# A fused attention and mixture-of-experts kernel: the opening's loads and stacks in another order, the second pair's rotation split between two engines, the router's norm and choice of experts in the last pair

## The diff under test

In the opening, the sines are loaded on SyncE's queue behind the first keys and no longer on ScalarE's behind the cosines, and the expert embedding and `tau` are loaded later, with the routing tables. The first pair's keys are stacked head by head: the second head's stack is issued once the queries are rotated too. VectorE, which had multiplied the second pair, now also adds up its sum (`rotated`); GpSimd splits the keys first and then the queries, and the keys' stacks are issued as soon as the keys are split. The embedding's norm (squares, sum on TensorE, root on ScalarE, Newton's step on VectorE) moves from the opening into the last pair's body, so the fold's constants are no longer scaled by it, and each token's logits are multiplied by it in `choose`. The sums over heads of the first twelve token tiles are made in the last pair as well, their choice right behind it, and only the last six tiles are chosen in `route`. Four operations and `SLOT` move behind the slots' one-hot matrices, with a semaphore of their own. The last fold takes the mixed tail ahead of the full rows. There are 12 matmuls on zeros ahead of the first scores in place of 18, behind the rotated queries rather than the root; 12 repeated transposes ahead of the first expert tile in place of 20; and the first multiplication of that tile waits for the high part of its tokens alone.

```diff
@@ -218,7 +218,7 @@
         acc_tail = [ps[:, CUT - MAIN // 2 - P:CUT - MAIN // 2], ps[:, CUT + MAIN // 2:CUT + MAIN // 2 + P]]
-        norm_ps = ps[:, 3072:3072 + E]
+        norm_ps = ps[:, 1600:1600 + E]
         total_ps = ps[:, 0:2 + E * T]
@@ -327,12 +327,12 @@
-            def stack_k(r, landed=None):
-                landed = landed or (stack_in[r], stack_in[r])
-                for u in range(2):
+            def stack_k(r, heads=range(2), landed=None):
+                for u in heads:
                     both = qk_split[u * DH:(u + 1) * DH, :, 1, :].bitcast(F32)
                     for half in range(2):
-                        sp.dma_start(k_st[r][u][half * DH:(half + 1) * DH, :, :].bitcast(F32), both).then_inc(landed[u], 16)
+                        sp.dma_start(k_st[r][u][half * DH:(half + 1) * DH, :, :].bitcast(F32),
+                                     both).then_inc(landed or stack_in[r], 16)
@@ -365,6 +365,7 @@
             sp.dma_start(raw[:, 1::2, :], qk[0, :, 1::2, :]).then_inc(first_k_in, 16)
+            sp.dma_start(sin_sb[:, 1, :], a["sin"]).then_inc(tables_in, 16)
             sp.dma_start(raw[:, 0::2, :], qk[0, :, 0::2, :]).then_inc(first_q_in, 16)
@@ -373,7 +374,10 @@
             sp.wait_ge(first_k_done, 1)
-            stack_k(0, (first_a, stack_in[0]))
+            stack_k(0, (0,), first_a)
+            sp.wait_ge(rope_done, 1)
+            stack_k(0, (1,))
             sp.dma_start(id_sb[:], a["ident"]).then_inc(consts_in, 16)
@@ -384,8 +388,10 @@
+            sp.wait_ge(second_k_done, 1)
+            stack_k(1)
             sp.wait_ge(rope_done, 2)
-            stack_k(1)
             stack_q(1)
@@ -395,6 +401,8 @@
             sp.dma_start(token[:], a["token"]).then_inc(route_in, 16)
+            sp.dma_start(emb_sb[:], a["emb_t"].rearrange("(c p) e -> p c e", p=P)).then_inc(route_in, 16)
+            sp.dma_start(tau_sb, a["tau"].partition_broadcast(P)).then_inc(route_in, 16)
@@ -473,7 +481,7 @@
             sp.wait_ge(x_stored, 16 * 2 * (B + 1))
-            sp.wait_ge(route_in, 16 * 2)
+            sp.wait_ge(route_in, 16 * 4)
             sp.wait_ge(zeroed, 16 * (MT - T))
@@ -501,19 +509,30 @@
-            def add_up(k, stacked, count, first=False):
+            def second_pair():
+                pool.wait_ge(mult_done, 2)
+                pool.wait_ge(first_a, STACKS // 2)
+                pool.wait_ge(stack_in[0], stacks_of(0, 1))
+                nc.gpsimd.tensor_tensor(hi[:, 1, :], by_cos[:, 1, :], by_sin[:, 1, :], ALU.add).then_inc(second_hi, 1)
+                pool.wait_ge(second_summed, 1)
+                pool.wait_ge(second_hi, 1)
+                nc.gpsimd.tensor_tensor(lo[:, 1, :], rotated[:, 1, :], hi[:, 1, :].bitcast(F32),
+                                        ALU.subtract).then_inc(second_k_done, 1)
+                nc.gpsimd.tensor_tensor(hi[:, 0, :], by_cos[:, 0, :], by_sin[:, 0, :], ALU.add).then_inc(hi_rope, 1)
+                pool.wait_ge(hi_rope, 1)
+                nc.gpsimd.tensor_tensor(lo[:, 0, :], rotated[:, 0, :], hi[:, 0, :].bitcast(F32),
+                                        ALU.subtract).then_inc(rope_done, 1)
+            def add_up(k, stacked, count):
...
-                if first:
-                    pool.wait_ge(first_a, STACKS // 2)
                 pool.wait_ge(stack_in[stacked], stacks_of(stacked, count))
...
-                if not first:
-                    pool.wait_ge(scores_ready, (k - 1) * TILES)
+                pool.wait_ge(scores_ready, (k - 1) * TILES)
                 pool.wait_ge(hi_rope, k)
@@ -526,13 +545,7 @@
             pool.wait_ge(cleared, 1)
-            add_up(1, 0, 1, first=True)
-            pool.wait_ge(consts_in, 16 * 6)
-            pool.wait_ge(emb_scale, 1)
-            by_emb = emb_n[:, 4, :].unsqueeze(1).to_broadcast([P, PB, E])
-            nc.gpsimd.tensor_tensor(fold_sb[:, :, 0:E], fold_sb[:, :, 0:E], by_emb, ALU.mult)
-            nc.gpsimd.tensor_tensor(fold_sb[:, :, FW:FP], fold_sb[:, :, FW:FP], by_emb, ALU.mult).then_inc(fold_scaled, 1)
+            second_pair()
             split_v(0, 0, first=True)
@@ -670,11 +683,23 @@
+            def router_norm():
+                pe.wait_ge(exp_done, PAIRS * TILES)
+                pe.wait_ge(sums_done, 1)
+                pe.wait_ge(emb_squared, 1)
+                for c in range(DC):
+                    last = nc.tensor.matmul(norm_ps, sums_r[:, 1, :].bitcast(F32), emb_sq[:, c, :], start=c == 0,
+                                            stop=c == DC - 1)
+                last.then_inc(emb_summed, 1)
             def body(p, r, half, first=False, last=False):
...
                         scores(p + 1, 1 - r, i, half + r)
+                    elif i == 3:
+                        router_norm()
                     turn(p, r, STEPS[i][0], first)
@@ -689,27 +714,20 @@
-            pe.wait_ge(sums_set, 1)
-            pe.wait_ge(emb_squared, 1)
-            for c in range(DC):
-                last = nc.tensor.matmul(norm_ps, sums[:, 1, :], emb_sq[:, c, :], start=c == 0, stop=c == DC - 1)
-            last.then_inc(emb_summed, 1)
             def keep_running(times):
...
             pe.wait_ge(zero_set, 2)
-            pe.wait_ge(emb_root, 1)
-            keep_running(18)
+            pe.wait_ge(rope_done, 1)
+            keep_running(12)
...
             pe.wait_ge(consts_in, 16 * 6)
-            pe.wait_ge(fold_scaled, 1)
             body(0, 0, 0, first=True)
@@ -721,7 +739,16 @@
             pe.wait_ge(lo_done, PAIRS * UNITS)
-            fold_b(PAIRS - 1, folded[0], folded_mix)
+            pe.wait_ge(o_evac, PAIRS * 2 - 1)
+            pe.wait_ge(tail_evac, 1)
+            rhs = fold_sb[:, PB - 1, :]
+            for h in range(2):
+                nc.tensor.matmul(folded_mix, out_tail[:, h, :, :].rearrange("p u s -> p (u s)"), rhs, start=h == 0, stop=h == 1)
+            pe.wait_ge(o_evac, PAIRS * 2)
+            for j in range(FULL):
+                last = nc.tensor.matmul(folded[0][:, j, :], out_t[:, 1, j * P:(j + 1) * P], rhs[:, E:FP], start=True, stop=True)
+            last.then_inc(fold_ready, 1)
@@ -731,7 +758,7 @@
             pe.wait_ge(hot_zero, 1)
-            pe.wait_ge(hot_done, 1)
+            pe.wait_ge(hot_done, 2)
             nc.tensor.matmul(total_ps, sums_r[:, 1, :], hot[:, 6:8 + E * T], start=True, stop=True).then_inc(counted, 1)
@@ -806,9 +833,9 @@
                     round_hi(p, r, STEPS[i][0], first)
-                    for at, what, n in extra:
+                    for at, what, *of in extra:
                         if at == i:
-                            what(n)
+                            what(*of)
                     if i == 1 and not first:
@@ -820,10 +847,7 @@
-            act.dma_start(emb_sb[:], a["emb_t"].rearrange("(c p) e -> p c e", p=P)).then_inc(emb_in, 16)
             act.dma_start(cos_sb[:, 1, :], a["cos"]).then_inc(tables_in, 16)
-            act.dma_start(sin_sb[:, 1, :], a["sin"]).then_inc(tables_in, 16)
-            act.dma_start(tau_sb, a["tau"].partition_broadcast(P)).then_inc(tau_in, 16)
@@ -832,9 +856,6 @@
                 nc.scalar.activation(t[:, 0, :], t[:, 1, :], ACT.Copy, scale=SCALE).then_inc(table_scaled, 1)
-            act.wait_ge(emb_clamped, 1)
-            nc.scalar.activation(emb_n[:, 1, :], emb_n[:, 0, :], ACT.Sqrt).then_inc(emb_root, 1)
@@ -856,8 +877,19 @@
             body(PAIRS - 2, 0, extra=tuple((2 * i + 2, square, i) for i in range(3)))
-            body(PAIRS - 1, 1, last=True)
-            evac(PAIRS - 1, 1)
+            def root():
+                act.wait_ge(emb_summed, 1)
+                nc.scalar.activation(emb_n[:, 1, :], norm_ps, ACT.Sqrt, bias=least).then_inc(emb_root, 1)
+            body(PAIRS - 1, 1, last=True, extra=((5, root),))
+            act.wait_ge(pv_done, PAIRS * VALUES)
+            act.wait_ge(fold_ready, PAIRS * 2 - 2)
+            nc.scalar.activation(out_tail[:, :, 1, :], acc_tail[1].rearrange("p (h s) -> p h s", h=2),
+                                 ACT.Identity).then_inc(tail_evac, 1)
+            nc.scalar.activation(out_t[:, 1, :], acc, ACT.Identity).then_inc(o_evac, 1)
             for t in range(3, (B - 1) * FULL):
@@ -870,7 +902,7 @@
-            act.wait_ge(first_set, 1)
+            act.wait_ge(first_slot, 1)
             slot = act.value_load(plan[0:1, SLOT, 0:1], min_val=0, max_val=1)
@@ -897,16 +929,22 @@
+            chosen = hot[:, 8:8 + E * T].rearrange("p (e t) -> p e t", e=E)
+            def choose(at):
+                some = [P, E, at.stop - at.start]
+                of, top, mine = raw_l[:, :, at], norm[:, 2, at], base[:, :, at]
+                chain(nc.vector.tensor_tensor(of, of, emb_n[:, 4, :].unsqueeze(2).to_broadcast(some), ALU.mult))
+                chain(over_experts(top, of, ALU.max))
+                chain(nc.vector.tensor_tensor(mine, of, top.unsqueeze(1).to_broadcast(some), ALU.is_ge))
+                chain(nc.vector.tensor_tensor(mine, mine, rank_w.unsqueeze(2).to_broadcast(some), ALU.mult))
```

(72 more changed lines are left out.)

## What the kernel has to compute

```python
# 4 batches x 8 heads, 576 positions, head size 64
q_rot, k_rot = rotate(q), rotate(k)              # x1*cos - x2*sin, x1*sin + x2*cos
scores = scale * np.matmul(q_rot, k_rot.transpose(0, 1, 3, 2))
attn = np.exp(scores - scores.max(-1, keepdims=True))
attn = attn / (attn.sum(-1, keepdims=True) + 1e-09)
x = np.matmul(attn, v)                           # then laid out as 2304 tokens x 512
xn = x / (np.linalg.norm(x, axis=-1, keepdims=True) + 1e-06)
en = expert_emb / (np.linalg.norm(expert_emb, axis=-1, keepdims=True) + 1e-06)
logits = xn @ en.T / tau                         # 8 experts
expert_idx = np.argmax(logits, axis=1)           # top 1, gate_w is its softmax probability
# for each expert: out[mask] = gate_w * (relu(x[mask] @ w1[e]) @ w2[e]), 512 -> 1024 -> 512
h = moe_out @ w_in                               # 512 -> 2048
out = (h - np.tanh(h)) @ w_out                   # 2048 -> 512
```

## The kernel as it stood

| what | value |
|---|---|
| median of 3 runs | 1072.72 us (1072.02 to 1073.09) |
| the profiled execution's own time | 1072.64 us |
| its span | 1070.4 us |
| TensorE busy | 998.2 us (93%) |
| VectorE busy | 597.4 us (56%) |
| ScalarE busy | 582.3 us (54%) |
| GpSimd busy | 424.8 us (40%) |
| bytes moved | 108.00 MB, mean 101 GB/s |

### One profiled run, no edit

The page is one execution under the profiler, slowest core; times in us unless marked ns, Lnnn a source line. Parts: engine busy times, 40 slices in busy tenths (PEclk is TensorE's granted clock), DMA queues, the critical chain, the costliest instruction groups (busy, mean ns, idle before and its releaser), DMA issues. The chain is left out here.

```text
span 1070.4 us, 18726 instructions
## 1 busy us (share of the span) xinstructions
PE 998.2 (93%) x5702; PEld 887.1 (83%) x5703; DVE 597.4 (56%) x1196; ACT 582.3 (54%) x1276; POOL 424.8 (40%) x228
## 2 busy tenths in 40 slices
PE   3899999999998799999999949999999999999996
PEld 3799899899997678888888747888989899898985
DVE  5577777777776741111111117776666666666664
ACT  2577777777776542322222226665565666656553
POOL 2998878888710259479967011210000000000000
PEclk9999999999999799999999979999999999999999
DMA  8767656565742465334431023420000000000001
GB/s 244 184 193 196 176 158 167 168 184 165 255 112 70 157 213 173 118 108 139 146 107 43 22 79 88 118 70 31 1 29 0 0 29 0 29 0 0 30 1 29
DMA packets 57203, 108.00 MB, mean 101 GB/s; under 512 B 18240, under 2 KB 23872, under 8 KB 54848
## 3 DMA queue, kind: packets, MB, share of 16 engines
q1 hardware_dynamic: 49552, 89.61, 28.5%
q0 software_dynamic: 3440, 11.27, 3.5%
q10 hardware_dynamic: 4160, 6.44, 1.7%
HBM read 61.89 MB, written 17.03 MB: 74 GB/s over the span
## 5 line engine op out<-in xcount | busy, mean ns | idle before, releaser
L1633 PE MATMUL hd_ps<-y_hi,w_hi 128*128 128x384 f32 x384 | 131.8, 343 | 8.1 <-DVE g_sb L1804 7.9
L1702 ACT ACTIVATE mag<-hd_ps 128x384 f32<-128x384 f32 x96 | 47.2, 492 | 153.1 <-PE hd_ps L1633 150.7
L1633 PE MATMUL hd_ps<-y_hi,w_lo 128*128 128x384 f32 x384 | 130.0, 338 | 0.0
L1633 PE MATMUL hd_ps<-y_lo,w_hi 128*128 128x384 f32 x384 | 129.8, 338 | 0.0
L1001 DVE TENSOR_REDUCE neg_max<-ps 128x1 f32<-128x576 f32 x144 | 108.1, 750 | 30.2 <-PE ps L573 27.6
L1017 DVE TENSOR_TENSOR pt_lo<-ps,pt_hi 128x512 fp32r<-128x512 f32 x144 | 99.2, 689 | 44.0 <-ACT pt_hi L776 42.4
L776 ACT ACTIVATE pt_hi<-ps 128x512 fp32r<-128x512 f32 x144 | 86.8, 604 | 60.0 <-PE ps L620 58.6
L1651 PE MATMUL o_ps<-w_hi,g_hi 128*128 128x512 f32 x288 | 115.1, 400 | 2.2 <-DVE g_lo L1813 2.2
L1813 DVE TENSOR_TENSOR g_lo<-g_sb,g_hi 128x384 fp32r<-128x384 f32 x96 | 53.5, 558 | 112.9 <-ACT g_hi L1717 112.9
L1651 PE MATMUL o_ps<-w_lo,g_hi 128*128 128x512 f32 x288 | 114.6, 398 | 0.0
L1651 PE MATMUL o_ps<-w_hi,g_lo 128*128 128x512 f32 x288 | 113.8, 395 | 0.0
(11 more groups left out here) (224 smaller groups left out, 2371.5 us busy)
## 6 DMA issues: line engine op xcount, KB each, us to landing
k_st<-qk_split SPq DMA_DIRECT2D x64, 288.0 KB, 4.5
raw_qk<-in_qk SPq DMA_DIRECT2D x14, 1152.0 KB, 5.3
w_stage<-in_w SPq DMA_DIRECT2D x28, 512.0 KB, 3.5
q_st<-qk_split SPq DMA_DIRECT2D x60, 144.0 KB, 3.4
y_rows<-y_row ACTq DMA_DIRECT2D x20, 256.0 KB, 2.2
raw_v<-in_v SPq DMA_DIRECT2D x32, 128.0 KB, 2.2
w_stage<-in_w_in SPq DMA_DIRECT2D x8, 512.0 KB, 3.7
token_rows<-in_w_out SPq DMA_DIRECT2D x16, 256.0 KB, 3.0
```

What stands on the lines that cost most here:

```text
L1633: op = nc.tensor.matmul(hd_ps[f % 2][:, 0:G], w[:, c, cols], y[:, c, :], start=c == 0 and h == 0, stop=c == DC - 1 and h == 2)
L1702: nc.scalar.activation(mag[r][:], hd_ps[r][:, 0:G], ACT.Abs).then_inc(mag_done, 1)
```

## Timing with the edit

Run time stayed within half a per cent, down by 0.46%.

| kernel | median | runs | ratio to before, 95% interval |
|---|---|---|---|
| before | 1072.39 us (1071.18 to 1073.88) | 7 | |
| changed | 1067.38 us (1066.63 to 1069.72) | 7 | 0.9954 (0.9944 to 0.9965) |

The account below looks back on a forecast made before the run. The prediction held the kernel bound by chains of waits, not TensorE's work, where the change acts. From 1072.7 us it took 3.8 (opening) and net 1.1 (routing's 2.3, last pair's cost 1.2): 1067.8 us, between 1065.0 and 1070.6.

Parts of the forecast that it names:

- The opening: Before the attention loop: the changed loads, rotation and stack order were to save 3.8 us.
- The attention loop is filled 97% by TensorE, so this is kept: Attention loop: the opening's 3.8 us gain was to survive the loop, since TensorE fills 97% of it.
- four adds on GpSimd: Opening: the second pair's stacked queries were said to be issued at 32.55 us, after four GpSimd adds.
- Sines sooner: Opening: sines landing sooner and fewer competing stacks were to start the first pair's exponentials chain 1 to 2.5 us earlier.
- Fewer stacks compete with the first queries: Opening: with sooner sines, this was to start the first pair's exponentials chain 1 to 2.5 us earlier.
- The norm's cost in the last pair: Last pair: the table load and Newton's steps, now among engines waiting on one another, were to cost about 1.2 us.
- Routing: Routing: four small operations off the path, the table load, eight fewer transposes and the earlier fold: about 2.3 us gained.
- The square root's table load no longer ends the stage: Routing: the 1.28 us table load was to stop ending the stage, within the 2.3 us gain.

## Afterwards

### Why the prediction came out as it did

**The total was right, two of its terms were not.** Forecast were 1067.8 us, within 1065.0 to 1070.6 us; measured were 1067.38 us. The kernel of before took 1072.39 us. The main causes are an opening that puts everything behind it 2.2 us earlier and a routing stretch shorter by about 2.5 us, less 1.7 us that the last pair costs more. That makes 3.0 us. The two traces are 5.3 us apart (spans of 1070.4 and 1065.1 us), and the other 2.3 us lie where TensorE's clock differed, below. So the size of the total was partly luck: the forecast gain of 4.9 us had counted 1.6 us too many for the opening and 0.5 us too few for the last pair's cost, and the difference in clock, which it didn't have, filled the gap.

**The opening was forecast at 3.8 us, kept whole. This step failed.** 3.4 us were there when the attention loop started (35.52 us against 38.89 us), but 2.2 us when its last pair did (329.13 us against 331.33 us). "The attention loop is filled 97% by TensorE, so this is kept" overlooked that GpSimd's chain to the third pair's stacks had not moved by as much: its full-width multiplications begin 0.8 us earlier (31.44 us against 32.26 us), and TensorE, now early, waited 1.0 us for the stacks at 55.24 us. The change itself holds that chain back: GpSimd's first split waits for all of the first pair's stacks, of which the second head's keys now go out behind the queries, and it started at 22.58 us against 23.41 us, though the first vector operation is 1.9 us earlier. With rotation and stacks of before and only the loads moved it started at 21.17 us, and the third pair's scores waited for nothing. With the first pair's v split on VectorE and not on GpSimd the wait was gone, and the distance of the evacuations around it fell from 10.05 to 8.78 us, that of the kernel before. Up to there the step was right: the second pair's queries were issued 3.25 us earlier (29.30 us against 32.55 us), where 3.5 us had been forecast. The forecast counted "four adds on GpSimd" ahead of them; the trace of before has three operations there, from 20.02 us on, which changed nothing in its sum.

**Sines sooner: right, and the traces make it the larger part.** With the loads alone as before, the first vector operation went from 6.70 to 8.88 us, the last pair started 1.54 us later and the kernel took 1069.76 us. With rotation and stacks undone and the embedding still out of the way, the last pair started only 0.9 us later (0.3 us at the loop's second evacuation), and the kernel took 1069.98 us. By the medians the two can't be told apart. With the loads as before, the embedding's 16 KB ahead of the tables and `tau` behind them went in 587 more packets under 512 bytes (651 against 64), and in the five slices of 0.225 us from 1.8 us on the transfers ran at 14 to 102 GB/s, where the changed kernel moved 174 to 369 GB/s. The Trainium skill, "DMA: Bandwidth & Descriptors", section "Why small descriptors are slow (HBM only)", says that each packet and each descriptor has a fixed cost, so that small ones waste bandwidth; the trace agrees in kind. The slow start alone delayed nothing, though: with the embedding first but the sines on SyncE's queue, the same slices ran at 15 to 109 GB/s and the first vector operation started at 6.73 us. With the sines behind the cosines but the embedding away it started at 6.38 us. So either move alone was enough to bring the sines forward.

**"Fewer stacks compete with the first queries": wrong.** From the first vector operation to the first scores are 13.43 us, and were 12.98 us; with the old stack order on the changed kernel, 12.95 us. The second head's keys now go out together with the queries. This order costs 0.5 us at the first scores and holds GpSimd back as said above.

**The norm's cost in the last pair, forecast at 1.2 us: right in kind, a little small.** It measured 1.7 us. With the norm computed in idle time of the opening, the stretch from the last evacuation of the pair ahead to the last value matmul fell from 16.03 to 14.37 us (before: 14.31 us). Between the same instructions of both traces the matmuls moved the chain by 0.7 us, the root with its table load by 0.3 us, as ScalarE had waited 0.6 us there anyway, and Newton's steps ahead of the last split by 0.7 us. The medians, 1067.37 us against 1067.38 us, don't show this gain: in that trace 1.6 us came back behind, where the matmuls on the slots took 3.33 us in place of 2.59 us and the 12 transposes ran at half clock.

**Routing, forecast at 2.3 us: right.** Between fixed instructions it is 0.7 us for fold and choice (from the last value matmul to the one that counts the tokens 5.01 us, before 5.70 us), 0.9 us for the four small operations that left the path (from the counting matmul to those that turn slots into indices 6.91 us, before 7.80 us), and 0.9 us for eight transposes, 1.05 to 1.26 us at half clock. The gain of the four operations doesn't hang on the rest of the change: with only them and the transposes changed on the kernel before, that distance was 6.90 us. With 20 transposes put back on the changed kernel it took 1068.71 us, too near its 1067.38 us to resolve them by medians. For fold and choice no trial stands alone.

**"The square root's table load no longer ends the stage": it had ended nothing before, but would have.** Between `gid` (the gather indices) and the experts' stage lie 5.0 us before and after, so the load took no longer than the gather beside it. But with the four operations moved on the kernel before and the load left in its place the distance was 5.71 us and the kernel took 1071.62 us, which its interval (0.9985 to 1.0002) doesn't tell from no change: it would have eaten 0.7 us of their 0.9 us. The Trainium skill, "ScalarE: Activation LUTs", section "What ACT_TABLE_LOAD costs", puts a switch at about 1.28 us for the load and 1.38 us of drain. The trace agrees on the load; of a drain it shows nothing, as in the kernel before the activation ahead ended at 366.05 us and the root started at 367.36 us, so here the switch took 1.3 us.

**What no step had: the clock.** 1.0 us of the difference between the two traces is the matmuls that turn slots into indices (2.59 us against 3.63 us; 2.65 to 3.33 us in six trials), and 1.5 us is the dense stage's first group (67.3 us against 68.8 us from its first multiplication to the next group's transposes), where TensorE was at half clock (1.2 GHz) from 647 to 650 us before. That stretch was in the two traces that carry the old opening and last pair, and in none of the other six. Those two took 68.3 and 68.8 us for the group, the other six 67.2 to 68.1 us, so the stretch alone doesn't make the whole 1.5 us. Whether starting 1 us earlier avoids it, or it is chance, was not tried and stays open; so does how much of these 2.3 us belongs to the change.

### What to carry to other kernels

A head start is kept only as far as every chain that feeds the loop moves with it: follow the second and third iteration's inputs, not only the first's, before a gain at the loop's start is counted. A transfer that the next iterations wait for counts too: here the second head's keys, issued later, held GpSimd's chain. A short calculation is cheapest where all its engines are idle; in the last iteration, where engines take turns, 0.95 us of tiny matmuls, a table load of 1.28 us and 1.3 us of tiny vector operations cost 1.7 us in the trace. Where two things end a stage within a few tenths of a microsecond, shortening one brings little: here the indices came 1.08 us earlier and the stage 0.36 us, until the load was moved as well.

### What the runs showed of the hardware

TensorE's clock did not fall and rise at the same instructions from one trace to the next. In the routing the granted clock fell to half between 346.5 and 351 us, came back for a few microseconds, fell again, and rose for good at 363.0 us in the changed kernel's trace and as late as 373.5 us in that of the kernel before with two routing parts changed. In the opening three of the eight traces had a half-clock stretch (20.5 to 41.0, 23.1 to 43.5 and 32.5 to 39.3 us) and five had none. The same 12 transposes took 1.47 us at full clock (2.4 GHz) and 2.46 to 2.77 us where it was half, and the first tile's multiplication moved by about a microsecond with it. The Trainium skill, "TensorE: Matmul & The Clock Gate", section "What's actually happening", says that the number of slow matmuls of one kernel differs from run to run; these traces, of kernels with the same code around the transposes, agree. For differences of 1 us, distances between instructions within a stage were a better measure than medians of 5 to 12 runs.
